# Where TensorE does MLP 1's second layer among the first-layer groups of MLP 2

## What was changed

In the long loop, with the slot as `cc`, the fourth to seventh `mlp1_down` of a half (numbers 3 to 6) each go one slot ahead. Number 3 now follows 1 and 2 in slot 1, numbers 4, 5 and 6 stand in slots 2, 3 and 4, and slot 5 has none. Numbers 0, 1, 2 and 7 stay. No other engine's instructions change, nor does the number of instructions or waits.

```diff
                         if has1(n):
                             if cc < 2 or cc == HALF - 1:
                                 mlp1_down(n, half, cc)
-                            if 1 <= cc < HALF - 2:
-                                mlp1_down(n, half, cc + 1)
+                            if cc == 1:
+                                mlp1_down(n, half, 2)
+                            if 1 <= cc < HALF - 3:
+                                mlp1_down(n, half, cc + 2)
```

## What the kernel has to compute

```python
# 8192 tokens (2 x 4096), d_model 192, d_ff 2048, 8 heads, 7 taps, float32
w = softmax(weight_gen)                          # over the 7 taps
x = einsum('bshk,bskhg->bshg', w, windows(x))    # causal 7-tap mix by head
h = x @ w_in1;  x = (h - tanh(h)) @ w_out1       # MLP 1
h = x @ w_in2                                    # MLP 2
P = a[0] + a[1]*h + a[2]*h**2 + a[3]*h**3
Q = 1 + abs(b[0])*abs(h) + abs(b[1])*h**2
out = (P / (Q + 1e-6)) @ w_out2
```

## Baseline

| | before |
|---|---|
| time, median of 3 runs | 1395.06 us (1394.65 to 1395.92) |
| profiled execution: own time, span | 1393.84 us, 1392.0 us |
| granted TensorE clock | 0.997 |
| PE busy | 1292.9 us (93%) |
| ACT busy | 1212.6 us (87%) |
| DVE busy | 1148.5 us (83%) |
| POOL busy | 987.9 us (71%) |
| the chain that ended last, by engine | issue 35%, POOL 33%, DVE 11%, PE 10%, ACT 8% |

### Profiler output for the unedited kernel

How to read it: one execution, slowest core, us unless ns; L and a number is a source line. 1 busy time by engine, 2 the same in 40 slices (tenths; PEclk the granted TensorE clock), 3 DMA queues, 4 the chain that set the end, 5 groups by cost and what they waited for, 6 DMA issues and landing times.

```text
span 1392.0 us, 20289 instructions
## 1 busy us (share of the span) xinstructions
PE 1292.9 (93%) x6016; PEld 1054.6 (76%) x6016; DVE 1148.5 (83%) x1754; ACT 1212.6 (87%) x1956; POOL 987.9 (71%) x717
## 2 busy tenths in 40 slices
PE   2999999999999999999999999999999999999977
PEld 1777877777877777877777877777778777877765
DVE  7978889787888878888787888878888787888798
ACT  3588889989899898989989899898989989899887
POOL 6697787767868677687767868677687767845532
PEclk9999999999999999999999999999999999999999
DMA  9200000000000000000000000000000000000000
GB/s 235 71 1 32 12 32 1 11 32 11 32 0 11 32 11 32 11 32 0 11 32 11 32 0 11 32 11 32 11 32 0 11 32 12 1 0 12 1 12 12
DMA packets 12256, 31.57 MB, mean 23 GB/s; under 512 B 1220, under 2 KB 7490, under 8 KB 11712
## 3 DMA queue, kind: packets, MB, share of 16 engines
q1 hardware_dynamic: 11936, 31.19, 7.1%
q10 hardware_dynamic: 288, 0.00, 0.0%
HBM read 24.89 MB, written 6.29 MB: 22 GB/s over the span
## 4 chain that ended last, share of the span: by engine, by line
issue 35%; POOL 33%; DVE 11%; PE 10%; ACT 8%; DMA 1%; POOLq 1%; ACTq 0%; SPq 0%; DVEq 0%
POOL prod L179 8%; POOL work L276 8%; POOL g_lo L261 8%; POOL mix_sum L167 7%; PE acc L438 3%; DVE work L577 2%; DVE hid L571 2%; DVE work L564 2%; ACT g L340 2%; POOL mix_sum L179 1%; DVE g L605 1%; PE hid L411 1%; ACT L340 1%; DVE work L643 1%; DMA work<-in_moe_w_in 1%
## 5 line engine op out<-in xcount | busy, mean ns | idle before, releaser
L276 POOL TENSOR_TENSOR work<-work 128x512 f32<-128x512 f32 x256 | 332.0, 1297 | 209.7 <-ACT work L368 209.2
L261 POOL TENSOR_TENSOR g_lo<-g,g_hi 128x512 fp32r<-128x512 f32 x256 | 333.3, 1316 | 174.3 <-ACT g_hi L306 173.1
L438 PE MATMUL acc<-down,work 128*128 128x192 f32 x2048 | 389.1, 333 | 39.5 <-DVE work L577 39.5
L438 PEld LDWEIGHTS acc<-down,work 128*128 128x128 f32 x2048 | 334.1, 190 | 100.7 <-DVE work L577 90.5
L411 PE MATMUL hid<-in_hi,up_hi 128*128 128x512 f32 x512 | 243.0, 475 | 31.9 <-DVE work L643 20.8
L605 DVE TENSOR_TENSOR g<-hid,g 128x512 f32<-128x512 f32 x256 | 171.2, 687 | 114.9 <-ACT g L340 113.8
L639 DVE TENSOR_TENSOR work<-work,hid 128x512 f32<-128x512 f32 x256 | 174.7, 682 | 90.8 <-ACT work L368 90.1
L340 ACT ACTIVATE g<-hid 128x512 f32<-128x512 f32 x256 | 149.8, 597 | 83.4 <-PE hid L415 77.5
L363 ACT ACTIVATE work<-hid,neg 128x512 f32<-128x512 f32 x256 | 197.2, 770 | 15.0 <-PE hid L415 14.7
L413 PE MATMUL hid<-in_hi,up_lo 128*128 128x512 f32 x512 | 204.1, 399 | 0.0
L415 PE MATMUL hid<-in_tail,up_tail_lo 128*128 128x512 f32 x512 | 203.9, 398 | 0.0
(11 more groups left out here) (77 smaller groups left out, 1903.0 us busy)
## 6 DMA issues: line engine op xcount, KB each, us to landing
x_rows<-in_x SPq DMA_DIRECT2D x14, 960.0 KB
out<-res SPq DMA_DIRECT2D x16, 384.0 KB, 2.3
work<-in_moe_w_in SPq DMA_DIRECT2D x2, 1024.0 KB, 9.5
work<-in_moe_w_in SPq DMA_DIRECT2D x4, 512.0 KB, 12.6
taps<-in_weight_gen SPq DMA_DIRECT2D x16, 112.0 KB, 2.0
work<-in_moe_w_out SPq DMA_DIRECT2D x1, 1536.0 KB, 19.2
down<-in_moe_w_out SPq DMA_DIRECT2D x1, 1536.0 KB, 9.8
x_rows<-in_x SPq DMA_DIRECT2D x1, 768.0 KB
```

The costliest lines, as they stand in the source:

```text
L261: nc.gpsimd.tensor_tensor(g1_lo[:, cc, :], g1[:, cc % G_SLOTS, :], g1_hi[:, cc, :].bitcast(F32), ALU.subtract).then_inc(lo1_ready, 1)
L276: nc.gpsimd.tensor_tensor(quad[:, jj % W_SLOTS, :], quad[:, jj % W_SLOTS, :], lin[:, jj % A_SLOTS, :], ALU.add).then_inc(q_ready, 1)
L438: mm = nc.tensor.matmul(acc2[:, t // 2, t % 2 * D:(t % 2 + 1) * D], acts[:, t * P:(t + 1) * P], down2[:, c, :], start=(c == 0 and t % 2 == ...
```

## On the chip

New time over old: 0.9927, so faster.

The kernel with the change takes 1385.46 us (median of 4 runs, 1384.76 to 1385.82), against 1395.49 us for the kernel before in the same comparison (1394.65 to 1396.73). The ratio is 0.9927, 95% interval 0.991 to 0.9944: faster by 10.0 us, or 0.7%. The profiled execution of it took 1385.70 us, with a span of 1383.9 us and a granted clock of 0.997, as before.

A forecast was written before the change was run, and what follows sets the result against it. The prediction took ACT and DVE, not PE, to set the long loop's pace: ACT's 0.34 us at chunk 6 less 0.15 at chunk 5 nets about 0.2, thirty halves give 6 us, forecast 1389.5 us, range 1384 to 1396.

The forecast's parts named there:

- That PE, busy 93% of the span, does not set the pace in the long loop: Long loop: PE, the busiest engine, waits 0.75 us for DVE ahead of chunk 2; ACT and DVE work almost without a gap.
- That the gain reaches the end through DVE's wait of 0.38 us for the first tanh of the next half: Next half's start: DVE waits 0.38 us for ACT's tanh, so ACT's gain of about 0.2 us per half reaches the end.
- The price at chunk 5: Long loop: chunk 5, moved from 688.73 to about 689.0, reaches ACT at 690.5 against 690.37, some 0.15 us late.
- The size of ACT's wait: Chunk 6 in the long loop: ACT's first pass starts 0.34 us late for PE's chunk, in some 30 full halves.
- the forecast's upper bound: Whole kernel: the gain is at most 30 times ACT's 0.34 us wait at chunk 6, about 10 us.
- The way to the other side: Long loop: later chunk 5 costs DVE 0.15 us in 30 halves, not regained at the tanh: 1399.5 us; slower 0.12.

## Looking back

### Why the prediction was right in its mechanism and short in its size

**The main cause.** The gain is a wait of ACT, not of PE. In the long loop ACT, from chunk 2 on, passed from chunk to chunk without a listed wait except at chunk 6, for which it waited 0.34 us. PE has an MLP 1 group and an MLP 2 group to do in each of slots 3, 4 and 5 and took 3.5 to 3.7 us from chunk to chunk there (3.64 from 688.73 to 692.37), where ACT took 3.10 us, so that PE's lead shrank and was used up at chunk 6. With the MLP 1 group out of that slot PE starts chunk 6 0.50 us sooner (17.55 instead of 18.05 us after the loop's table load), ACT starts it 0.37 us sooner (19.19 instead of 19.56), and 28 of the 29 distances between the table loads are 0.35 to 0.39 us shorter. Together the 29 are 10.1 us shorter in the profiles, against 10.0 us between the measured medians (1395.49 to 1385.46 us). Two runs separate it from the filling of PE's wait. With that wait filled as in the change but slot 5 still full the kernel took 1396.04 us beside 1394.74 us for the kernel before, no gain; with PE's wait left as it was but four of the five matmuls of slot 5's group left out it took 1382.08 us, with the whole gain and a little more.

**That PE, busy 93% of the span, does not set the pace in the long loop:** right. Where four matmuls were left out in slot 5, 0.94 us less work for PE in a half made the half 0.45 us shorter and not 0.94, and the filling of its wait of 0.7 us brought nothing. The Trainium skill, "Perfetto Trace Analysis", section "Identifying the Most-Contended Engine", has the engine with the highest occupancy improved first, but says that TensorE's matmul busy share is not to be read that way and points to its share of the peak FLOPs, which no row here gives, and to its weight-load share. The trace agrees as far as it goes: the weight-load share is 76%, ACT's 87% is then the highest of the shares of the page, and a gap on ACT was worth about its length where a gap on PE was worth nothing.

**That the gain reaches the end through DVE's wait of 0.38 us for the first tanh of the next half:** right. Up to that tanh DVE's times did not move: counted from the table load of an even half, its first product of chunk 6 starts at 21.95 us before and 21.97 us after. ACT's work from chunk 6 on lies about 0.37 us sooner, its tanh too, and DVE, whose listed wait is gone, starts its first product of the next half 0.38 us sooner and its last MLP 2 chunk behind that. Up to ACT's chunk 6 the times of ACT and DVE lie within 0.04 us of where they were.

**The price at chunk 5: this is the step that failed.** The prediction put chunk 2 0.3 us later, let chunks 3 to 5 "follow by as much", and had ACT 0.15 us late at chunk 5, which cut the 0.34 us to 0.2 and thirty halves to 6 us. Chunk 2 did come 0.26 us later. But the delay shrank on the way to 0.17 us at chunk 3 and 0.11 to 0.12 at chunk 5. Chunk 2 to chunk 3 took 2.43 us before and 2.34 after: the first two matmuls of chunk 2 started 0.33 us apart behind the wait and 0.23 us apart without it. In odd halves, where the old wait stood ahead of chunk 3, chunk 5 came only 0.05 us later.

A delay of 0.12 us costs nothing there. By the 1.51 us that the prediction put between PE's start of a chunk and ACT's, the old chunk 5 could have reached ACT at 690.24 us, and ACT came to it at 690.37, so 0.13 us were to spare. In the 28 ordinary loops ACT has no wait for chunk 5 after the change. It starts it 0.03 to 0.04 us later all the same, which builds up over chunks 2 to 5 with no wait listed. In the kernel that has the third group in slot 1 but keeps slot 5 full, ACT starts chunk 5 at 16.04 us, 0.01 sooner than before. So the 0.04 us are not the price that was forecast, and what they come from is not shown.

**The size of ACT's wait** was a little too small as well. From chunk 5 to chunk 6 ACT's starts lay 3.51 us apart before (690.37 to 693.88) and 3.10 us after (685.84 to 688.94), so the wait listed as 0.34 us cost 0.41. Less the 0.03 to 0.04 at chunk 5, that is 0.37 us per half where the forecast had 0.2. Over the 29 distances between table loads that would be 10.7 us; the one that grew by 0.18 us, because the third group had no room there, brings it down to the 10.1 us of the profiles. That the measured 10.0 us lies right at the forecast's upper bound, 30 times 0.34, is partly luck: the wait was taken too small, and the third group was taken to fit in every loop. (Its own sum, 6 us off 1395.06, gives 1389.1 us, not 1389.5.)

**The way to the other side,** that a later chunk 5 would cost DVE time in every half, is real. In the change itself it comes about in two of the 30 long loops, where the third group finds almost no wait to fill. Before, PE had waited there 0.16 us ahead of chunk 3 in one and not at all in the other, against 0.67 us or more elsewhere; with the third group chunk 5 came 0.70 and 0.75 us later, ACT waited 0.23 and 0.21 us for it, and the one of these two halves that lies between table loads grew by 0.18 us where all others shrank. The forecast took the wait of one loop for that of every half. The loss showed most when slot 5 was emptied without the third group in slot 1: in even halves chunk 3 then came 1 us later than in the change, ACT waited 0.38 and 0.46 us at chunks 4 and 5, DVE with it, the even half grew by 0.54 us, and the kernel took 1399.80 us, beside 1394.74 us for the kernel before. The third group is what makes the emptying of slot 5 affordable: it puts work into a wait of PE that nobody else was waiting for.

### What to carry to other kernels

In a loop in which several engines hand chunks to each other, look for the gap on the engine that otherwise has none, follow it to what PE did just ahead, and move from there work that has no deadline. Such work costs little where PE already waits for others. It costs time as soon as a later chunk arrives after its reader is free: before moving it, add up from start to start whether each later chunk still arrives in time, and do so for every kind of loop that the kernel has, the last rounds too. A filled wait on the busiest engine is no gain in itself; in the run that only filled it, PE waited 0.79 us in the emptied slot instead, and the time stayed.

### What was unexpected on the hardware

The idle time that a row lists is less than what the wait costs. On ACT consecutive instructions overlap, as in these rows of the kernel before, timeline of ACT around its chunk 5 and its chunk 6:

```profile
689.84 0.60 ACT L393 ACTIVATE hid<-work 128x512 f32<-128x512 f32 x1
...
692.94 0.60 ACT L393 ACTIVATE hid<-work 128x512 f32<-128x512 f32 x1
```

Without a wait the next instruction started 0.53 us after the first of these (690.37), though it lasts 0.60 us; with the wait listed as 0.34 us the next started 0.94 us after the second (693.88). The wait cost 0.41 us. On PE it is more. Timeline of PE before, the last matmul ahead of chunk 2's wait:

```profile
677.96 0.39 PE L423 MATMUL acc<-g_lo,down_tail 128*128 128x512 f32 x1
```

From there to the chunk's start at 679.11 were 1.15 us, where matmuls in a running stream start 0.23 to 0.24 us apart. So a wait listed as 0.75 us was room for 0.92 us of work, and a group of five matmuls, 1.17 us from start to start, moved the chunk by only 0.26.

The switch of ACT's tables was cheaper than stated. The Trainium skill, "ScalarE: Activation LUTs", section "What ACT_TABLE_LOAD costs", gives 1283 ns for the load and about 1380 ns for a drain with it. The trace agrees on the load, 1.28 us, and shows no such drain: in the timeline of ACT after the change the last exponential starts at 696.13 us, the load at 696.75 and the tanh at 698.05.

```profile
696.13 0.60 ACT L393 ACTIVATE hid<-work 128x512 f32<-128x512 f32 x1
696.75 1.28 ACT L340 ACT_TABLE_LOAD   x1
698.05 1.09 ACT L340 ACTIVATE g<-hid 128x512 f32<-128x512 f32 x2
```
